# Alternating the turns of the probabilities with the gate's low products

**Trace summary.** How to read it: one execution, slowest core, us unless ns; L and a number is a source line. 1 busy time by engine, 2 the same in 40 slices (tenths; PEclk the granted TensorE clock), 3 DMA queues, 4 the chain that set the end, 5 groups by cost and what they waited for, 6 DMA issues and landing times.

```text
span 599.6 us, 11695 instructions
## 1 busy us (share of the span) xinstructions
PE 592.1 (99%) x3485; PEld 509.3 (85%) x3485; DVE 431.8 (72%) x931; ACT 378.2 (63%) x769; POOL 297.3 (50%) x228
## 2 busy tenths in 40 slices
PE   8999999999999999999999999999999999999997
PEld 5888888888888888888888889899898989999895
DVE  6877787878778787755663677668876678876664
ACT  5776666666666666654455468565776666775663
POOL 7247555666555565654555354435353442535341
PEclk9999999999999999999999999999999999999999
DMA  6799733223231311023322300000010000100001
GB/s 184 214 259 260 213 112 103 73 68 88 78 93 54 89 52 37 1 74 108 105 103 76 103 2 2 0 0 2 1 72 0 0 2 1 71 0 2 0 0 70
DMA packets 21135, 41.52 MB, mean 69 GB/s; under 512 B 3040, under 2 KB 11488, under 8 KB 21088
## 3 DMA queue, kind: packets, MB, share of 16 engines
q1 hardware_dynamic: 20512, 40.75, 24.1%
q10 hardware_dynamic: 576, 0.20, 0.2%
HBM read 37.80 MB, written 3.15 MB: 68 GB/s over the span
## 4 chain that ended last, share of the span: by engine, by line
PE 96%; DVE 2%; issue 1%; DMA 0%; ACT 0%; DVEq 0%; ACTq 0%
PE ps_y L677 15%; PE ps_y L669 14%; PE ps_y L671 14%; PE ps_h L641 7%; PE ps_h L649 7%; PE ps_h L654 7%; PE ps_h L876 4%; PE ps_h L877 4%; PE ps_h L875 4%; PE ps_b L586 3%; PE ps_b L577 2%; PE ps_s L876 2%; PE ps_s L875 2%; PE ps_s L877 2%; PE ps_y L613 1%; PE ps_b L597 1%
## 5 line engine op out<-in xcount | busy, mean ns | idle before, releaser
L669 PE MATMUL ps_y<-g_hi,wout_hi 128*128 128x512 f32 x384 | 150.1, 391 | 0.1
L671 PE MATMUL ps_y<-g_hi,wout_lo 128*128 128x512 f32 x384 | 149.8, 390 | 0.0
L677 PE MATMUL ps_y<-g_lo,wout_hi 128*128 128x512 f32 x384 | 106.1, 397 | 0.0
L1671 POOL TENSOR_TENSOR wout_lo<-w_raw,wout_hi 128x512 fp32r<-128x512 f32 x48 | 64.8, 1351 | 44.8 <-ACT wout_hi L1022 44.8
L1653 POOL TENSOR_TENSOR k_lo<-qk_raw,qk_hi 128x512 fp32r<-128x512 f32 x31 | 46.0, 1483 | 81.9 <-DVE qk_hi L1173 81.9
L669 PEld LDWEIGHTS ps_y<-g_hi,wout_hi 128*128 128x128 f32 x384 | 72.1, 188 | 15.5 <-issue 0.8
L671 PEld LDWEIGHTS ps_y<-g_hi,wout_lo 128*128 128x128 f32 x384 | 72.1, 188 | 14.1
L677 PEld LDWEIGHTS ps_y<-g_lo,wout_hi 128*128 128x128 f32 x384 | 69.9, 188 | 12.9
L1665 POOL TENSOR_TENSOR win_parts<-w_raw,win_parts 128x512 fp32r<-128x512 f32 x48 | 69.6, 1450 | 15.5 <-ACT win_parts L915 12.3
L1451 DVE TENSOR_SCALAR g_hi<-square,gate 128x512 fp32r<-128x512 f32 x48 | 49.7, 1036 | 35.8 <-ACT square L1048 35.1
L1102 ACT ACTIVATE relu<-h_sums 128x512 f32<-128x512 f32 x48 | 30.4, 633 | 58.5 <-DVE h_sums L1535 56.3
(11 more groups left out here) (185 smaller groups left out, 1454.1 us busy)
## 6 DMA issues: line engine op xcount, KB each, us to landing
w_raw<-w_in SPq DMA_DIRECT2D x32, 512.0 KB, 4.4
qk_raw<-qk_in SPq DMA_DIRECT2D x62, 192.0 KB, 3.3
values<-v_in SPq DMA_DIRECT2D x40, 132.0 KB, 2.3
out<-staged SPq DMA_DIRECT2D x12, 256.0 KB, 2.3
qk_raw<-lead_in SPq DMA_DIRECT2D x5, 192.0 KB, 2.5
w_raw<-lead_in SPq DMA_DIRECT2D x4, 192.0 KB, 3.1
qk_raw<-lead_in SPq DMA_DIRECT2D x4, 128.0 KB, 3.1
w_raw<-lead_in SPq DMA_DIRECT2D x4, 128.0 KB, 2.9
```

Of the source, the lines that this page charges most:

```text
L669: nc.tensor.matmul(ps_y[:, k, 0:n], wout_hi[:, j % 2, k * P:(k + 1) * P], g, start=bank_read is not None, stop=False)
L671: nc.tensor.matmul(ps_y[:, k, 0:n], wout_lo[:, j % 2, k * P:(k + 1) * P], g, start=False, stop=False)
L677: nc.tensor.matmul(ps_y[:, k, 0:n], wout_hi[:, j % 2, k * P:(k + 1) * P], g_lo[:, j % 2, 0:n], start=False, stop=stop).then_inc(down_done, 1)
L1671: nc.gpsimd.tensor_tensor(wout_lo[:, j % 2], raw[:, CT:], wout_hi[:, j % 2], ALU.subtract).then_inc(wout_lo_done, 1)
```

**Starting point.**

| what | number |
| --- | --- |
| time, median of 3 runs | 602.85 us (601.39 to 602.93) |
| the profiled execution | 601.43 us, span 599.6 us |
| PE busy | 592.1 us (99%) |
| DVE busy | 431.8 us (72%) |
| ACT busy | 378.2 us (63%) |
| POOL busy | 297.3 us (50%) |
| granted TensorE clock | 1.0 of full speed |

**Task.**

```python
# attention: B=2, H=8, S=768, D=64, n_global=8, n_local=96
scores = q @ k.T / sqrt(D) - slope[h] * dist        # kept: global keys, and the last 96 keys
a = softmax(where(keep, scores, -1e9))
x = (a @ v)                                         # rows: 1536 tokens x 512
# two layers, d_model=512, d_ff=2048
h = x @ w_in;  g = s * relu(h)**2 + b;  x = g @ w_out
h = x @ w_in2; g = relu(h)**2;          out = g @ w_out2
```

**Change tried.** In each step that has both a turn and a product of the previous step, one low product is issued behind each of the four turns, in place of four turns and then four low products. `pt_ready` still rises with the fourth turn, which now stands behind three of the low products. The wait for the gate's low part, which stood behind the fourth turn, stands behind the first one (and is repeated before each product). The one step at the boundary of two rounds, where the turns stand inside `up`, stays as it was. No instruction of TensorE but these waits is added or taken away.

```diff
-            def transpose_scaled(n, j, bank):
+            def transpose_scaled(n, j, bank, between=lambda c: None):
 
                 pe.wait_ge(probs_scaled, 2 * scaled(n) + 2)
                 for seg in range(2):
@@
                         c = 2 * seg + h
                         last = nc.tensor.transpose(bank[:, c * P:(c + 1) * P],
                                                    probs[:, j % 2, h * WIN + seg * P:h * WIN + (seg + 1) * P], ident[:])
-                last.then_inc(pt_ready, 1)
+                        if c == HP - 1:
+                            last.then_inc(pt_ready, 1)
+                        between(c)
@@
-                def turn():
+                def turn(between=lambda c: None):
                     if new:
...
-                        transpose_scaled(n, j, ps_b)
+                        transpose_scaled(n, j, ps_b, between)
@@
                     if begun:
                         down_hi(s - 1, before_j, CT, bank_read_of(u) if first and j == 1 else None)
-                    turn()
-                    if begun:
-                        down_lo(s - 1, before_j, CT, first and j == 0)
+                    if new and begun:
+
+                        turn(lambda c: down_lo(s - 1, before_j, CT, first and j == 0, banks=(c,)))
+                    else:
+                        turn()
+                        if begun:
+                            down_lo(s - 1, before_j, CT, first and j == 0)
```

**Effect.** Change in run time: +0.27%.

The kernel took 603.38 us (603.26 to 604.65, 13 runs) against 601.72 us before (601.39 to 602.93, 13 runs): a ratio of 1.0027, 95% interval 1.002 to 1.0034. The profiled execution took 603.26 us with a span of 601.5 us, 1.8 us more than the profiled execution before (601.43 us); the granted clock was 1.0 again.

The account below looks back on a forecast made before the run. TensorE was taken to set the end in the rounds with attention (chain 96% PE). Alternation losing under 1 us and the late copy at most 0.8 us made no measurable change likeliest: 603.2 us, range 599.0 to 606.5.

Parts of the forecast that it names:

- Alternated pairs cost the same as four turns and four low products.: TensorE, 30 steps: four alternated pairs take 1.40 us against 1.37, losing 0.03 us per step, under 1 us in all.
- A turn has its own pace.: TensorE, between high products and next scores: each turn costs about 0.115 us, four about 0.46 us, read as its own pace.
- The late copy costs 0 to 0.1 us at each of eight tile ends, at most 0.8 us.: Tile ends: fourth turn 0.69 us later, so ScalarE's copy ends near 170.47, just where value products begin (170.48).
- A slower end at 611 us: Low products behind turns: each pays 0.09 us atop a whole turn, three more times in 30 steps, 8 us; chance 0.26.
- A faster end at 596 us: Turns: 0.115 us is mostly a weight load that 512-column products hide; half saved, 7 us; chance 0.24.

**Why the prediction was right, and which of its terms was off.**

The prediction said 603.2 us and no measurable change; the kernel took 603.38 us against 601.72 before, a ratio of 1.0027 (1.002 to 1.0034). The change, 0.27%, is clear of the noise but small, and the mechanism, a little from the alternation and a little from a late copy, was right. That the time was met within 0.2 us is in good part luck: the prediction stood on a time before of 602.85 us, the median of three runs, so it forecast about 0.35 us more, and 1.66 us came. Its two terms at their upper ends, 0.9 us for the alternation and 0.8 us for the copy, would have made 1.7 us; the split was the other way round, and the larger part came from the term that it had put lower.

**Main cause.** The 1.66 us (1.8 us in the profiled executions) are for the most part a wait of TensorE at the ends of tiles. The fourth turn of a pair stands three low products later, so ScalarE's copy of the turned probabilities starts later, and where the next step opens with the value products that read it, PE waits. With the alternation in the last pair of each tile alone, 8 steps of 30, the span was 1.3 us longer; in the first three pairs alone, 0.4 us. With nothing alternated, but all four low products ahead of the last pair's turns, the copy came later still and the loss was 2.7 us of span (604.46 us). So most of the loss follows the copy's lateness and not the interleaving. In the changed kernel's own trace the distances that hold the wait are 1.2 us longer: 0.11 to 0.13 us at five tile ends, 0.04 us at two and 0.53 us at the last. The remaining 0.6 us are 0.02 us in each of the 30 steps that alternate.

**"Alternated pairs cost the same as four turns and four low products."** Right. The prediction took 1.40 us for the four pairs against 1.37 before; measured, last high product to next scores, it was 1.61 us against 1.60 with one high product included. With the alternation in the first three pairs of a tile alone, its own cost was 0.4 us in 22 steps, 0.02 each, where 0.03 was forecast. The gain that the change could have brought, a turn's 0.115 us hidden behind a 512-column product, does not exist here: turns and low products add up in any order that was run, at 0.23 us and 0.115 us.

**"A turn has its own pace."** Supported as far as tried. Had PE waited for the load of the low product behind each turn, halving that load would have shortened the pair. The load was recorded at 0.13 us in place of 0.19, and the pair stayed at 0.34 to 0.345 us. The Trainium skill's page "TensorE: Matmul & The Clock Gate", section "LDWEIGHTS (loading the stationary operand)", has a load's time go with its columns (P / 1.2 ns); as an estimate from that page, 107 ns for 128 columns and 53 ns for 64, a pair bound by it would have fallen by 53 ns. This case's trace agrees on the fall of the load's record (188 to 135 ns) and shows none of the pair. What sets a turn's pace was not found: a kernel with turns of 64 rows made each pair longer, 0.64 us, by a new wait of its own.

**"The late copy costs 0 to 0.1 us at each of eight tile ends, at most 0.8 us."** This term was too small: it came to 1.2 us, and with the last pairs alone alternated to 1.3 us of span, about 0.1 of it the alternation's own cost. Two things were missing. First, the prediction let the copy end at the very moment at which the value products had begun, about 170.47 against 170.48 us in the trace before, and counted nothing for the handover. After the change the copy ends 171.26 us and the value products begin 171.39 us, 0.13 us later: at the five tile ends inside the program's loops the copy must be done that much earlier to cost nothing, and each lost 0.11 to 0.13 us. At two ends written out outside the loops the handover was 0.05 us, and each lost 0.04 us. These seven, 0.68 us in sum, are near the bound of 0.1 us each. Second, and this is what broke the bound, it took all eight tile ends as alike. The last one has no score products between the low products and the value products, and with them goes the 0.47 us in which a copy can hide. Before, its copy ended 0.23 us ahead of the value products (252.75 and 252.98 us); 0.7 us later it was in the way, and PE sat idle for 0.44 us. That one end lost 0.53 us.

**The two other outcomes that the prediction named.** A slower end at 611 us needed each low product behind a turn to pay 0.09 us on top of a whole turn. The records do show nearly every low product behind a turn at 0.48 us in place of 0.39, but it is also recorded about 0.09 us earlier, 0.03 us behind the turn's start, and a pair took 0.345 us, which is a turn's 0.115 us and a product's 0.23. A faster end at 596 us needed half of each turn's 0.115 us hidden behind a low product; none was.

**What to carry to other kernels.**

On an engine that is busy throughout, reordering its own instructions pays only if some order lets them overlap; add up the distances between starts in both orders before expecting a gain. When a reorder moves the instruction that releases another engine, follow that engine's work to its reader, count the handover (0.05 us here, 0.13 us inside loops) as well as the work, and do it for each place where the reader stands, above all the odd one (the last tile, which had 0.47 us less room than the others).

**What the runs showed of the hardware that was not expected.**

- From the recorded end of ScalarE's copy to the start of the matmuls that waited for it took 0.13 us at the five tile ends inside loops and 0.05 us at the three written out, in every kernel in which the copy came late. What makes the difference was not tested.
- Turns of 64 rows between products of 128 rows took more, not less: a pair of 0.64 us against 0.345 with whole turns, 27 us in the kernel. The load for the half turn waited 0.25 us on average before it began.
- The recorded duration of a product behind a turn rises from 0.39 to 0.48 us and its recorded start moves about 0.09 us earlier, while turn and product together still take 0.345 us; the distance between starts, over a whole group, is what can be trusted.
- Halving the columns of a weight load shortened its record from 0.19 to 0.13 us and changed no time that could be measured (603.21 us against 603.38).
